# Attention inside a two-layer expert kernel: turning the probabilities in blocks of 128 columns, with values laid out in blocks of heads

## The chip, the cores and the metric

The kernel runs on one NeuronCore of one Trainium2 chip. The metric is the device time of one execution in microseconds. Its engines are named as in the profile: PE (TensorE, the matrix engine; PEld is its weight load), DVE (VectorE), ACT (ScalarE), POOL (GpSimd) and SP (the queue that issues most transfers).

## What is computed

The reference is attention, a dense two-layer part with a leaky activation, and a routed two-layer part of eight experts, one after the other. The change touches attention alone:

```python
batch, n_heads, seq, head_dim = (8, 8, 576, 64)
pool = 8                                   # 8 neighbouring keys and values are averaged: 72 of each
k_p = k.reshape(B, H, Sp, pool, D).mean(axis=3)
v_p = v.reshape(B, H, Sp, pool, D).mean(axis=3)
scores = scale * np.matmul(q, k_p.transpose(0, 1, 3, 2))
attn = np.exp(scores - max); attn = attn / (sum(attn) + 1e-09)
return np.matmul(attn, v_p)
...
h = x @ w_in; g = max(h, 0) + alpha * min(h, 0); x = g @ w_out     # 4608 tokens, 512 -> 2048 -> 512
...                                                                # then each token's best expert, 512 -> 1024 -> 512
```

## The kernel before

All 4608 tokens (8 batches of 576) are worked on in order. Attention goes in 36 steps of 128 queries (`QB`), and the dense part in 9 tiles of 512 tokens (`TT`), so that a tile needs four steps. A step holds rows of one batch, or, where a batch ends in the middle of it (steps 4, 13, 22, 31), of two; `spans(s)` lists them.

A step consists of these parts. `scores` (L740, PE) gives for each of 128 queries the 8 x 72 scores. `row_max`, `shift` (DVE), `exps` (ACT), `row_scale` (DVE) and `norm` (POOL) make probabilities of them, 128 rows by 576 columns, in `prob`. `turn_probs` (L760, PE) turns these by a product with the identity: one for each head, 72 columns wide, into eight blocks of 128 columns on 72 rows (1024 columns, two PSUM banks). `copy_turned` (L1450, ACT) copies them to SBUF (`probt`). `values` (L781, PE) multiplies a head's 72 pooled values (the weights, 72 rows by 64 columns) with its turned probabilities, and a pair of heads fills the two halves of the 128 output rows. `x_out` (L1462, ACT) copies the result and SP stores it; the first four steps keep it on the chip (`first_x_hi`, L1455, and `first_x_lo`, L1119).

The pooled values of a batch (`vp`) come from four loads of 72 rows with two heads each (`load_v`, SP). The eight neighbours are added on DVE (`reduce_values`, L1065: one sum over 1024 columns) for batches 1 and 2 and half of batch 0, and on POOL (`pool_values`, L1756 to L1760: three additions of 512, 256 and 128 columns) for the rest. Two batches' values are held.

The order is written out by hand. The four first steps run before the tiles, as one chain with filler products (L992) between. Then the loop over tiles has 16 slots (f = 0 to 15), each with 12 products of the first layer (L821) and 12 of the second (L837). In four slots of a tile (`VALUES`) stands a step of the next tile: `turn_probs`, the first layer's products of the slot, `values`, `scores` of the following step, then the second layer's. DVE, POOL and SP have the same slots: `k_at` and `v_at` say which chunk of keys and values is loaded and pooled in which. For batch 1 these are slots 0, 2, 3, 4 of the first tile; for batch i + 2 slots 10 to 13 of tile i. Each engine takes its instructions in the order written and waits on semaphores; `values` waits for the copy (`turned_copied`) and, in a step with a new batch, for all of its pooled values (`v_reduced`, `v_pooled`). After the last step, at about 810 us, the routed part follows, with no attention in it.

Of the kernel before, what the change touches and what calls it, by code (L numbers as in the profile page):

```python
# [16 lines left out]
P = 128  # L17
HEADS, SEQ, HD = 8, 576, 64
BATCH = 8
# [3 lines left out]
PAIRS = HEADS // 2  # L23
DM = HEADS * HD
# [81 lines left out]
def constants(nc, sb, sem, A):  # L106

    c = dict(
        ident=sb("ident", [P, P], F32),
        before=sb("before", [P, P], BF16),  # L110
# [8 lines left out]
        slot_i=sb("slot_number_i", [P, NSLOT], I32),  # L119
        table=sb("slot_table", [P, 3, NSLOT], I32),  # L120
# [101 lines left out]
def stages(nc, c, A, x_dram, win_hi, win_lo, wout_hi, wout_lo, y_dram, list_dram, ring, out):  # L222
# [3 lines left out]
    with ExitStack() as ctx:  # L226
# [15 lines left out]
        def share(first, parts, *shape):  # L242
# [5 lines left out]

        sizes = [QBUFS * PAIRS * QB, SEQ, 2 * PAIRS * KEYS, 2 * POOL * HD, 2 * HEADS * HD, 2 * HEADS * KEYS,
                 HEADS * QB, PAIRS * QB]  # L250
# [4 lines left out]
        v = share(at[3], KEYS, 2, POOL * HD)  # L255
        vp = share(at[4], KEYS, 2, HEADS, HD)
        prob = share(at[5], QB, 2, HEADS, KEYS)
        probt = share(at[6], KEYS, HEADS * QB)
        xo = share(at[7], P, PAIRS, QB)
# [82 lines left out]
        v_first = [sem(f"v_first{i}") for i in range(1, PAIRS)]  # L342
        w_loaded = [sem(f"w_loaded{i}") for i in range(WBUFS)]
        k_summed, v_reduced, v_pooled, v_tree = sem("k_summed"), sem("v_reduced"), sem("v_pooled"), sem("v_tree")
# [39 lines left out]
        v_dram = A["v"].rearrange("(b p) n -> b p n", p=KEYS)  # L384
# [26 lines left out]

        def v_chunk(n):

            if 1 <= n < PAIRS:
                return (g_full[0:KEYS, :, :], emb[0:KEYS, 4:6, :], emb[0:KEYS, 6:8, :])[n - 1]
            return v[:, :, :]

        def v_rows_loaded(n):
            return 1 if n == 0 else n - 2

        def v_by_pool(n):

            return n in (0, 2) or n >= 3 * PAIRS
# [103 lines left out]
        def turned_at(s):  # L527
            return y_ps[0:KEYS, 0:2, :] if s < FIRST and s % 2 else att[0:KEYS, :, :]

        def probt_at(s):  # L530
            return g_full[0:KEYS, :, :].rearrange("p a n -> p (a n)") if s < FIRST and s % 2 else probt[:, :]
# [19 lines left out]
        def _(sp):  # L551
# [128 lines left out]
            for n in range(1, PAIRS):  # L680
                load_v(n)
# [1310 lines left out]
```

## Time and profile before

| | us |
|---|---|
| median of 3 runs (range) | 1438.87 (1436.43 to 1439.27) |
| the profiled execution | 1435.18 |
| its span | 1433.5 |
| PE busy in the span | 1415.5 |
| PEld busy | 1166.3 |
| DVE, ACT, POOL busy | 794.9, 606.1, 686.3 |

The span runs from the first to the last instruction of the profiled execution. A busy PE is one in which at least one product is under way; products overlap, so that the duration of one is longer than the time from one to the next. An f32 product has two records in the trace (two passes), a transpose and an fp32r product one. A form as 128*72 is the rows and columns of the weights.

### The profile page before, as it was taken

To read this page: it belongs to the slowest core of one execution; us is meant where nothing else is said; L and a number is where in the kernel's file an instruction comes from. 1 tells how busy PE (TensorE), PEld (TensorE's weight loads), DVE (VectorE), ACT (ScalarE), POOL (GpSimd) and SP (SyncE) were. 2 spreads that over 40 slices of the span, in tenths; PEclk is the share of its full clock that TensorE was granted. 3 is DMA by queue.
4 is the path that set the end of the run, shared out by engine and by line. 5 is a ranking of instruction groups with operands and counts; after the bars stand their busy time and mean duration, and the time that the engine had idled before them with its cause. 6 is when DMAs were issued, how large, how long until landed. Compare 5 with 4: busy or idle time off the path is not lost.

```text
span 1433.5 us, 21529 instructions
## 1 busy us (share of the span) xinstructions
PE 1415.5 (99%) x7469; PEld 1166.3 (81%) x7469; DVE 794.9 (55%) x1498; ACT 606.1 (42%) x938; POOL 686.3 (48%) x613
## 2 busy tenths in 40 slices
PE   8999999999999999999999999999999999999997
PEld 7888888888888888888888888888888878887876
DVE  7656677676776767766666576680002810056660
ACT  5333332222232232232322222544676666766664
POOL 4552244253253352352232243475666766678773
PEclk9999999999999999999999999999999999999999
DMA  8544131131131230221110122354333963469641
GB/s 251 166 116 155 39 100 62 26 115 45 46 95 44 56 115 30 71 68 30 60 45 15 38 88 60 110 175 128 89 87 89 218 185 94 87 143 248 146 115 27
DMA packets 145478, 138.90 MB, mean 97 GB/s; under 512 B 87900, under 2 KB 104284, under 8 KB 145248
## 3 DMA queue, kind: packets, MB, share of 16 engines
q1 hardware_dynamic: 59200, 99.20, 22.1%
q10 hardware_dynamic: 78144, 19.41, 8.5%
q0 software_dynamic: 8032, 18.93, 4.2%
q8 instruction: 65, 1.06, 0.3%
q14 instruction: 37, 0.30, 0.1%
HBM read 92.34 MB, written 29.43 MB: 85 GB/s over the span
## 4 chain that ended last, share of the span: by engine, by line
PE 91%; DVE 4%; ACT 2%; DMA 1%; issue 1%; POOL 1%; SPq 0%; ACTq 0%; DVEq 0%; POOLq 0%
PE y_ps L837 26%; PE h_ps L821 25%; PE y_ps L977 15%; PE y_ps L943 15%; PE h_ps L781 3%; PE step_ps L740 2%; PE step_ps L760 2%; PE h_ps L955 1%; DVE weight_parts L1264 1%; DMA y_rows<-g_full 1%; DVE weight_parts L1259 1%; DVE rank_in_list L1204 0%; ACT L1431 0%; DMA y_rows<-in_k 0%; DVE shared L1054 0%
## 5 line engine op out<-in xcount | busy, mean ns | idle before, releaser
L1775 POOL TENSOR_TENSOR g_lo<-g_full,g_hi 128x512 fp32r<-128x512 f32 x144 | 193.1, 1341 | 514.9 <-ACT g_hi L1474 514.9
L821 PE MATMUL h_ps<-x_hi_in,weight_parts 128*128 128x512 f32 x1144 | 376.2, 392 | 0.0
L837 PE MATMUL y_ps<-weight_parts,g_hi 128*128 128x512 f32 x1152 | 359.6, 393 | 0.3 <-POOL g_lo L1775 0.3
L1474 ACT ACTIVATE g_hi<-g_full 128x512 fp32r<-128x512 f32 x144 | 91.1, 632 | 517.0 <-PE y_ps L837 413.7
L821 PEld LDWEIGHTS h_ps<-x_hi_in,weight_parts 128*128 128x128 f32 x1144 | 214.8, 188 | 43.8
L837 PEld LDWEIGHTS y_ps<-weight_parts,g_hi 128*128 128x128 f32 x1152 | 213.1, 188 | 45.7 <-POOL g_lo L1775 0.7
L943 PE MATMUL y_ps<-weight_parts,x_hi_in 128*128 (+1 forms) x1032 | 242.1, 390 | 1.3 <-DVE weight_parts L1264 0.7
L943 PEld LDWEIGHTS y_ps<-weight_parts,x_hi_in 128*128 128x128 f32 x1032 | 193.2, 188 | 42.3 <-issue 2.5
L837 PE MATMUL y_ps<-weight_parts,g_lo 128*128 128x512 f32 x576 | 224.6, 390 | 0.0
L821 PE MATMUL h_ps<-x_lo_in,weight_parts 128*128 128x512 f32 x572 | 222.8, 390 | 0.0
L1131 DVE TENSOR_SCALAR g_full<-h_ps,alpha 128x512 f32<-128x512 f32 x144 | 107.5, 747 | 194.7 <-PE h_ps L821 192.3
L1150 DVE CUSTOM_DVE_ANT_0 junk<-y_rows,emb_all 128x512 bf16<-128x512 f32 x256 | 183.5, 764 | 0.0
L1259 DVE CAST weight_parts<-shared 128x1024 fp32r<-128x1024 f32 x29 | 33.5, 1154 | 268.3 <-PE y_ps L943 268.3
L977 PE MATMUL y_ps<-weight_parts,x_lo_in 128*128 (+1 forms) x528 | 130.4, 396 | 1.5 <-POOL x_lo_in L1854 1.5
L837 PEld LDWEIGHTS y_ps<-weight_parts,g_lo 128*128 128x128 f32 x576 | 108.1, 188 | 23.0
L821 PEld LDWEIGHTS h_ps<-x_lo_in,weight_parts 128*128 128x128 f32 x572 | 107.5, 188 | 21.4
L977 PEld LDWEIGHTS y_ps<-weight_parts,x_lo_in 128*128 128x128 f32 x528 | 98.3, 189 | 21.6 <-issue 1.9
L977 PE MATMUL y_ps<-weight_parts,g_hi 128*128 (+1 forms) x336 | 105.8, 396 | 0.0
L1134 DVE SCALAR_TENSOR_TENSOR g_full<-h_ps,g_full 128x512 f32<-128x512 f32 x144 | 99.5, 691 | 4.9
L1847 POOL TENSOR_TENSOR x_hi_in<-shared,x_hi_in 128x512 fp32r<-128x512 f32 x43 | 62.1, 1445 | 66.1 <-ACT x_hi_in L1600 56.1
L1829 POOL DMA_INDIRECT out_rows_dram<-y_rows,slot_entry x43 | 53.3, 1239 | 47.5 <-ACT y_rows L1622 37.6
L977 PEld LDWEIGHTS y_ps<-weight_parts,g_hi 128*128 128x128 f32 x336 | 61.5, 188 | 11.8
(231 smaller groups left out, 1763.8 us busy)
## 6 DMA issues: line engine op xcount, KB each, us to landing
shared<-in_w SPq DMA_DIRECT2D x8, 2048.0 KB, 10.0
emb_all<-in_w SPq DMA_DIRECT2D x8, 2048.0 KB, 9.3
y_dram<-y_rows SPq DMA_DIRECT2D x9, 1024.0 KB, 4.3
shared<-in_q SPq DMA_DIRECT2D x34, 256.0 KB, 2.9
shared<-in_v SPq DMA_DIRECT2D x29, 288.0 KB
x_dram<-shared SPq DMA_DIRECT2D x32, 256.0 KB, 3.2
y_rows<-x_dram SPq DMA_DIRECT2D x32, 256.0 KB, 3.4
shared<-in_k SPq DMA_DIRECT2D x26, 288.0 KB, 2.8
```

Source lines behind the costliest of these rows:

```text
L821: mm = pe.matmul(h_ps[:, f % 2, :], w[:, k, f * P:(f + 1) * P], x[:, k, :], start=(n == 0), stop=(n == 3 * DC - 1))
L837: mm = pe.matmul(y_ps[:, j, :], a[:, f % 2, j * P:(j + 1) * P], w[:, f, :], start=(f == 0 and n == 0), stop=(f == FC - 1 and n == 2))
L943: mm = pe.matmul(hr_ps[:, h, :], x[:, n % 2, k, :], wt(part, k * EF + h * 512), start=(k == 0 and t == 0), stop=(k == DC - 1 and t == 2))
L977: mm = pe.matmul(o_ps[n % 2], ht_part(n, f // HALF, hp)[:, f % HALF, :], wt(part, f * DM), start=(step == 0 and t == 0), stop=(step == EFC ...
L1131: dve.tensor_scalar(g_full[:, f % 2, :], h_ps[:, f % 2, :], 0.0, c["alpha"][:, f:f + 1], ALU.min, ALU.mult).then_inc(h_neg, 1)
L1134: dve.scalar_tensor_tensor(out=g_full[:, f % 2, :], in0=h_ps[:, f % 2, :], scalar=0.0, in1=g_full[:, f % 2, :], op0=ALU.max, op1=ALU.add). ...
L1150: dve.tensor_tensor_reduce(dot_junk[n % 2], y[:, j, :], emb[:, e, :], 1.0, 0.0, ALU.mult, ALU.add, logit[:, j, e:e + 1]).then_inc(dotted, 1)
L1259: dve.tensor_copy(ring[:, unit, 0, cols], src[:, cols]).then_inc(e_w_hi, 1)
L1474: act.activation(gh[:, f % 2, :], g_full[:, f % 2, :], ACT.Copy).then_inc(gh_done, 1)
L1775: pool.tensor_tensor(gl[:, f % 2, :], g_full[:, f % 2, :], gh[:, f % 2, :].bitcast(F32), ALU.subtract).then_inc(gl_done, 1)
L1829: pool.indirect_dma_start(out=out, out_offset=bass.IndirectOffsetOnAxis(ap=slot_entry[:, v, 0:1], axis=0), in_=yb[:, n % 2, :], in_offset= ...
L1847: pool.tensor_tensor(xt_lo[:, n % 2, :, :], xt, xt_hi[:, n % 2, :, :].bitcast(F32), ALU.subtract).then_inc(x_lo_cols, 1)
```

## The change

The 576 columns of probabilities are treated as one row of 576, and turned in four blocks of 128 columns and one of 64, so that head h's keys stand on rows 72h to 72h + 71 of the 576 turned rows. The host gives q and k in an order of heads in which the columns of the scores are those of the heads 0 to 7, and v as one matrix of 576 rows (head, key) by 64 x 8. Values are pooled in five chunks of 128 rows (the last of 64, `VLAST`), and each chunk's sum (`v_sum`) is then spread into one or two blocks of 128 columns, multiplied with a table of ones and zeros (`own`, made by POOL at the start) so that a row has its values in its own head's half of the columns and zeros in the other. A pair p of heads is then two products over the rows of the chunks p and p + 1, added up in PSUM, each with weights of 128 columns, in place of two products with weights of 64 columns each. `turned_copied` counts two copies a step (512 columns on 128 rows, 128 columns on 64 rows). The fifth load of a batch has slot 1 of the first tile, or slot 14 of a later one. As built, the transpose of 64 columns is placed on a 128 by 64 part of the array and the product over 64 rows on a 64 by 128 part, as the products of L781 (128 by 64) and L740 (64 by 128) of before are.

The core of the diff:

```diff
         def turned_at(s):
-            return y_ps[0:KEYS, 0:2, :] if s < FIRST and s % 2 else att[0:KEYS, :, :]
+            bank = y_ps if s < FIRST and s % 2 else att
+            return bank[:, 0, :], bank[0:VLAST, 1, 0:QB]
...
         def v_at(i, f):
-            if i == 0 and f in (0, 2, 3, 4):
-                return PAIRS + max(f - 1, 0)
-            if i <= BATCH - 3 and 10 <= f <= 13:
-                return PAIRS * (i + 2) + f - 10
+            if i == 0 and f < VC:
+                return VC + f
+            if i <= BATCH - 3 and 10 <= f < 10 + VC:
+                return VC * (i + 2) + f - 10
             return None
+
+        def spread(engine, n, m):
+
+            rows, blocks = v_height(n), v_blocks(n)
+            wide = [rows, blocks.stop - blocks.start, 2, HD]
+            return engine.tensor_tensor(vp[0:rows, (n // VC) % 2, blocks, :].rearrange("p k (i d) -> p k i d", i=2),
+                                        v_sum[0:rows, m, :].unsqueeze(1).unsqueeze(1).to_broadcast(wide),
+                                        c["own"][0:rows, blocks, :].unsqueeze(3).to_broadcast(wide), ALU.mult)
...
-                out = turned_at(s)
-                for h in range(HEADS):
-                    mm = pe.transpose(out[:, h // 4, (h % 4) * QB:(h % 4 + 1) * QB],
-                                      prob_at(s)[:, h, :], c["ident"][0:QB, 0:QB])
-                mm.then_inc(turned, 1)
+                main, last = turned_at(s)
+                rows = prob_at(s).rearrange("q h n -> q (h n)")
+                for n in range(VC - 1):
+                    pe.transpose(main[:, n * QB:(n + 1) * QB], rows[:, n * P:(n + 1) * P], c["ident"][0:QB, 0:QB])
+                pe.transpose(last, rows[:, (VC - 1) * P:], c["ident"][0:QB, 0:QB]).then_inc(turned, 1)
...
-                turned_probs = probt_at(s)
+                main, last = probt_at(s)
                 for p in range(PAIRS):
                     for b, first, end in spans(s):
-                        for i in range(2):
-                            h = 4 * i + p
-                            mm = pe.matmul(out[HD * i:HD * (i + 1), p * QB + first:p * QB + end], vp[:, b % 2, 2 * p + i, :],
-                                           turned_probs[:, h * QB + first:h * QB + end], start=True, stop=True)
+                        for n in (p, p + 1):
+                            rows = VLAST if n == VC - 1 else P
+                            x = last[:, first:end] if n == VC - 1 else main[:, n * QB + first:n * QB + end]
+                            mm = pe.matmul(out[:, p * QB + first:p * QB + end], vp[0:rows, b % 2, p + n, :], x,
+                                           start=(n == p), stop=(n > p))
...
             def reduce_values(n):
...
+                m = v_dve_count(n)
+                dve.wait_ge(v_reduced, m - 1)
+                dve.tensor_reduce(v_sum[0:rows, 0, :], v_chunk(n).rearrange("p (d j) -> p d j", j=POOL),
+                                  AX_X, ALU.add).then_inc(v_summed, 1)
+                dve.wait_ge(v_summed, m)
+                if m == 1:
+                    dve.wait_ge(c["own_ready"], 3)
                 if b >= 2:
                     dve.wait_ge(av_done, steps_through(b - 2))
-                dve.tensor_reduce(vp[:, b % 2, h:h + 2, :], v_chunk(n).rearrange("p h (d j) -> p h d j", j=POOL),
-                                  AX_X, ALU.add).then_inc(v_reduced, 1)
+                spread(dve, n, 0).then_inc(v_reduced, 1)
...
+            reduce_values(4)
```

On PE, a plain step in the tile loop. L760 and L781 are the transposes and the values of before, L740 the scores, L821 and L837 the two layers (`step_ps` and `h_ps` are PSUM, `shared` holds probabilities and values; sizes are the output's rows by columns). Before:

```order
L760 MATMUL step_ps<-ident,shared 72x128 x8
L821 MATMUL h_ps<-x_hi_in,weight_parts 128x512
L821 MATMUL h_ps<-x_lo_in,weight_parts 128x512
...
L781 MATMUL h_ps<-shared 64x128 x8
L740 MATMUL step_ps<-shared 128x72 x8
L837 MATMUL y_ps<-weight_parts,g_hi 128x512 x2
```

The same place on PE now (L796 and L797 are the transposes, L817 the values, L775 the scores, L857 and L873 the layers):

```order
L796 MATMUL step_ps<-ident,shared 128x128 x4
L797 MATMUL step_ps<-ident,shared 64x128
L857 MATMUL h_ps<-x_hi_in,weight_parts 128x512
L857 MATMUL h_ps<-x_lo_in,weight_parts 128x512
...
L817 MATMUL h_ps<-shared 128x128 x8
L775 MATMUL step_ps<-shared 128x72 x8
L873 MATMUL y_ps<-weight_parts,g_hi 128x512 x2
```

Eight transposes have become five; the eight products of values stay eight, at the same place, with an output twice as high.

On DVE, at the start: the row scale of step 2, the sums of values that DVE makes for batch 0, and the scale and norm of step 3. Before:

```order
L1102 TENSOR_REDUCE row_sum<-shared 128x8
L1106 TENSOR_SCALAR row_sum<-row_sum 128x8
L1109 RECIPROCAL row_scale<-row_sum 128x8
L1065 TENSOR_REDUCE shared<-g_full 72x128
L1065 TENSOR_REDUCE shared<-emb_all 72x128
L1106 TENSOR_SCALAR row_sum<-row_sum 128x8
L1109 RECIPROCAL row_scale<-row_sum 128x8
L1092 TENSOR_TENSOR y_rows<-y_rows,row_scale 128x576
```

The same place on DVE now (L1101 is the sum, L577 the spread):

```order
L1144 TENSOR_REDUCE row_sum<-shared 128x8
L1148 TENSOR_SCALAR row_sum<-row_sum 128x8
L1151 RECIPROCAL row_scale<-row_sum 128x8
L1101 TENSOR_REDUCE shared<-g_full 128x64
L577 TENSOR_TENSOR shared<-shared,own_columns 128x256
L1101 TENSOR_REDUCE shared<-emb_all 128x64
L577 TENSOR_TENSOR shared<-shared,own_columns 128x256
L1101 TENSOR_REDUCE shared<-emb_all 64x64
L577 TENSOR_TENSOR shared<-shared,own_columns 64x128
L1148 TENSOR_SCALAR row_sum<-row_sum 128x8
L1151 RECIPROCAL row_scale<-row_sum 128x8
L1134 TENSOR_TENSOR y_rows<-y_rows,row_scale 128x576
```

Two instructions have become six, ahead of the scale and norm of step 3.

## Rows read from the trace of the kernel before

**Rows 1.** Page, parts 1 and 2: busy us (share) and instructions; granted clock by slice.

```profile
PE 1415.5 (99%) x7469; PEld 1166.3 (81%) x7469; DVE 794.9 (55%) x1498; ACT 606.1 (42%) x938; POOL 686.3 (48%) x613
PEclk9999999999999999999999999999999999999999
```

**Rows 2.** Chain of waits, 36 to 90 us: start us, us, what.

```profile
55.07 1.08 PE h_ps L781 x32
...
71.05 0.87 PE step_ps L760 x8
71.92 2.75 PE h_ps L821 x12
74.67 1.02 PE h_ps L781 x16
75.69 1.05 PE step_ps L740 x16
76.74 2.95 PE y_ps L837 x12
79.69 2.72 PE h_ps L821 x12
```

**Rows 3.** Groups of PE by form: rows*columns of weights, output | busy us, mean ns.

```profile
L781 PE MATMUL h_ps<-shared 72*64 72x128 f32 x480 | 32.8, 279 | 0.6 <-DVE x_lo_in L1119 0.6
...
L955 PE MATMUL h_ps<-ident,g_full 128*128 128x128 f32 x196 | 29.3, 277 | 2.9 <-ACT g_full L1536 2.8
```

**Rows 4.** Groups of PEld (weight loads) by form: busy us, mean ns.

```profile
L781 PEld LDWEIGHTS h_ps<-shared 72*64 72x64 f32 x608 | 29.7, 137 | 12.3 <-issue 10.2 <-ACT shared L1450 2.1
...
L857 PEld LDWEIGHTS y_ps<-emb_cols,shared 128*128 128x128 f32 x32 | 4.0, 191 | 0.2
```

**Rows 5.** Waits of PE and of PEld: us in total, times, longest us.

```profile
PE h_ps L955 <- ACT g_full L1536: 2.8, 1, 2.8
```

```profile
PEld h_ps L781 <- issue: 10.2, 28, 0.8
```

**Rows 6.** Chain of waits, 0 to 36 us: start us, us, what.

```profile
21.80 1.05 PE h_ps L781 x16
...
23.86 0.59 ACT x_hi_in L1455
...
25.31 1.10 PE h_ps L781 x16
26.41 1.12 PE h_ps L781 x16
...
27.55 0.61 ACT x_hi_in L1455
...
28.20 1.21 PE h_ps L792 x4
```

**Rows 7.** Timelines of PEld at 922 us and of PE at 1010 us.

```profile
922.86 0.97 PEld L857 LDWEIGHTS y_ps<-emb_cols,shared 128*128 128x128 f32 x8
```

```profile
1010.57 0.60 PE L955 MATMUL h_ps<-ident,g_full 128*128 128x128 f32 x4
```

**Rows 8.** Timeline of DVE: sums of values in the first tile.

```profile
41.46 1.21 DVE L1065 TENSOR_REDUCE shared<-shared 72x128 f32<-72x1024 f32 x1
...
46.44 1.22 DVE L1065 TENSOR_REDUCE shared<-shared 72x128 f32<-72x1024 f32 x1 [1.30 <-DMA shared<-in_v]
...
51.59 1.22 DVE L1065 TENSOR_REDUCE shared<-shared 72x128 f32<-72x1024 f32 x1 [0.75 <-DMA shared<-in_v]
```

**Rows 9.** Groups of POOL, ACT and DVE: busy us, mean ns | idle before, releaser.

```profile
L1775 POOL TENSOR_TENSOR g_lo<-g_full,g_hi 128x512 fp32r<-128x512 f32 x144 | 193.1, 1341 | 514.9 <-ACT g_hi L1474 514.9
...
L1756 POOL TENSOR_TENSOR shared<-shared 72x512 f32<-72x512 f32 x21 | 26.7, 1273 | 16.7 <-DMA shared<-in_v 16.7
...
L1758 POOL TENSOR_TENSOR shared<-shared 72x256 f32<-72x256 f32 x21 | 12.9, 614 | 1.6
L1760 POOL TENSOR_TENSOR shared<-shared 72x128 f32<-72x128 f32 x21 | 9.0, 427 | 1.6
```

```profile
L1450 ACT ACTIVATE shared<-step_ps 72x1024 f32<-72x1024 f32 x34 | 34.2, 1006 | 2.7 <-PE step_ps L760 2.2 <-PE h_ps L781 0.5
```

```profile
L1134 DVE SCALAR_TENSOR_TENSOR g_full<-h_ps,g_full 128x512 f32<-128x512 f32 x144 | 99.5, 691 | 4.9
```

More of the change, by code:

```diff
@@ L23 @@
 PAIRS = HEADS // 2
+VC = -(-HEADS * KEYS // P)
+VLAST = HEADS * KEYS - (VC - 1) * P
+VBLOCKS = 2 * PAIRS
+assert VC == PAIRS + 1 and 2 * KEYS - P == 16
 DM = HEADS * HD
@@ L109, in constants @@
         ident=sb("ident", [P, P], F32),
+        own=sb("own_columns", [P, VBLOCKS, 2], F32),
         before=sb("before", [P, P], BF16),
@@ L254, in stages @@
         ksum = share(at[2], P, 2, PAIRS, KEYS)
[L255 to L259, printed above, removed]
+        v = share(at[3], P, POOL * HD)
+        vp = share(at[4], P, 2, VBLOCKS, 2 * HD)
+        v_sum = share(at[5], P, 2, HD)
+        prob = share(at[6], QB, 2, HEADS, KEYS)
+        probt = share(at[7], P, VC * QB)
+        xo = share(at[8], P, PAIRS, QB)
         mx = sb("row_max", [QB, 2, HEADS], F32)
@@ L341, in stages @@
         k_first = [sem(f"k_first{i}") for i in range(1, PAIRS)]
-        v_first = [sem(f"v_first{i}") for i in range(1, PAIRS)]
+        v_first = [sem(f"v_first{i}") for i in range(1, VC)]
         w_loaded = [sem(f"w_loaded{i}") for i in range(WBUFS)]
+        v_summed = sem("v_summed")
         k_summed, v_reduced, v_pooled, v_tree = sem("k_summed"), sem("v_reduced"), sem("v_pooled"), sem("v_tree")
@@ L410, in k_kt, with v_height, v_blocks @@
             return 1 + n // PAIRS if n < 2 * PAIRS else n - 5
+        def v_height(n):
+            return VLAST if n % VC == VC - 1 else P
         def v_chunk(n):
-            if 1 <= n < PAIRS:
-                return (g_full[0:KEYS, :, :], emb[0:KEYS, 4:6, :], emb[0:KEYS, 6:8, :])[n - 1]
-            return v[:, :, :]
+            if 1 <= n < VC:
+                return (g_full[:, 0, :], emb[:, 4, :], emb[:, 6, :], emb[0:VLAST, 5, :])[n - 1]
+            return v[0:v_height(n), :]
+        def v_blocks(n):
+            c = n % VC
+            return slice(max(2 * c - 1, 0), min(2 * c, VBLOCKS - 1) + 1)
         def v_rows_loaded(n):
-            return 1 if n == 0 else n - 2
+            return 1 if n == 0 else n - (VC - 2)
         def v_by_pool(n):
-            return n in (0, 2) or n >= 3 * PAIRS
+            return n in (0, 2) or n >= 3 * VC
         def v_pool_count(n):
@@ L634, in tile @@
                     n = v_at(i, f)
-                    if n is not None and n + 1 < BATCH * PAIRS:
+                    if n is not None and n + 1 < BATCH * VC:
                         load_v(n + 1)
@@ L679, in _ @@
             load_q(3)
-            for n in range(1, PAIRS):
+            for n in range(1, VC):
                 load_v(n)
@@ L1057, in reduce_values @@
             def reduce_values(n):
-                b, h = n // PAIRS, 2 * (n % PAIRS)
-                if 1 <= n < PAIRS:
+                b, rows = n // VC, v_height(n)
+                if 1 <= n < VC:
                     dve.wait_ge(v_first[n - 1], 16)
@@ L1448, in copy_turned @@
                 elif s == 1:
-                    act.wait_ge(v_reduced, v_dve_count(1))
-                act.activation(probt_at(s).rearrange("p (b n) -> p b n", b=2), turned_at(s),
-                               ACT.Copy).then_inc(turned_copied, 1)
+                    act.wait_ge(v_summed, v_dve_count(1))
+                for into, bank in zip(probt_at(s), turned_at(s)):
+                    act.activation(into, bank, ACT.Copy).then_inc(turned_copied, 1)
             def first_x_hi(s):
@@ L1965, in columns @@
     def columns(x, step):
-        x = np.asarray(x).transpose(0, 2, 1, 3).reshape(TOK // step, step, PAIRS, P)
+        x = np.asarray(x)[:, [PAIRS * i + p for p in range(PAIRS) for i in range(2)]]
+        x = x.transpose(0, 2, 1, 3).reshape(TOK // step, step, PAIRS, P)
         return x.transpose(0, 2, 3, 1)
@@ L1971 @@
     k = np.ascontiguousarray(columns(inputs["k"], SEQ)).reshape(BATCH * PAIRS * P, SEQ)
[L1972 removed]
+    v = np.asarray(inputs["v"]).reshape(BATCH, HEADS, KEYS, POOL, HD).transpose(0, 1, 2, 4, 3)
     arrays = {
```

77 lines of the change are left out of this document (49 added, 28 removed).

## The prediction

> **What bounds the kernel now.** I read the page's shares first: TensorE is busy 99% of the 1433.5 us span, the others 42 to 55%, and the granted clock is in its highest tenth in every slice [rows 1]. A busy share doesn't yet say that TensorE sets the end, so the chain of waits comes next. In the stretch in which attention runs beside the first expert layer (36 to 810 us) it is nothing but TensorE rows that touch each other [rows 2]. The longest wait that TensorE has anywhere is 2.8 us, far behind attention [rows 5]; GpSimd stands idle 514.9 us before its g_lo work, and so has room [rows 9]. What the change adds to TensorE between 36 and 810 us is therefore added to the time one for one, and what it takes away is won. Only the start (up to 28 us) is a chain across engines [rows 6].
>
> **How long one product takes now.** There are 36 steps of 128 queries. A plain step has 8 products of values, and the trace has 16 records, since an f32 product runs as two passes; they take 1.02 us on the chain [rows 2]. The form is 72*64: each uses half of the array's columns, and the two heads of a pair go to different halves. 16 records in 1.02 us is 64 ns each, although one lasts 279 ns [rows 3] and its weight load 137 ns [rows 4]. So they run in pairs: 8 pairs of passes by about 109 ns is 0.87 us, and 0.15 us is left over. A pass that needs the whole array can't be half of such a pair. What does it cost alone? The nearest rows are L857 (128*128, f32 in two passes, only 8 moving columns): (0.97 - 0.19) / 7 = 0.111 us from one weight load to the next [rows 4, 7]; and L955 (128*128, 128 moving columns, a transpose): (0.60 - 0.28) / 3 = 0.107 us [rows 3, 7]. Few moving columns don't make it shorter, so the 128 weight columns set it. I take 0.111 us for a pass.
>
> **The change, term by term.**
> (a) Transposes. Before: eight of 72 columns, 0.87 us, 109 ns each. After: four of 128 and one of 64 columns, 5 x 0.109 = 0.55 us, by itself 0.33 us less. But the one of 64 columns uses half of the array. Changes between full and part use have a price in the trace: 0.15 us on entering (1.02 - 0.87 in the values; the scores have about the same, 1.05 - 8 x 0.111), and on coming back the 12 products of L837 take 2.95 us where 2.72 us is usual, 0.23 us [rows 2]. The queue's own waits agree: the weight loads of L781 come late by 10.2 us in 28 steps [rows 5]. With the switch: 0.55 + 0.15 + 0.20 = 0.90 us, 0.03 more than before. Bounds: -0.33 (nothing is paid, as by the transposes of 72 columns, after which L821 takes 2.75) to +0.05.
> (b) Values in a plain step. Still 16 passes, but each on the full array, the last two on 64 rows. 16 x 0.111 = 1.78 us. The entry into part use moves from the scores to those last two, so values and scores together are 1.78 + 0.15 + 0.89 = 2.82 us, before 1.02 + 1.05 = 2.07: +0.75 us. Bounds: +0.70 (0.107 a pass) to +0.92 (a second switch is paid).
> (a) and (b) over the 28 plain steps behind the first four: 28 x 0.78 = +21.8 us.
> (c) Four steps hold two batches. There the same number of instructions is doubled by halving the columns to 64: before 32 records in 1.08 us [rows 2], which the pairs and the short columns allowed. After: 32 passes whose weights are 128 columns wide, and by the L857 rows 64 moving columns save nothing: 3.55 us. The 64-row products now come twice, with a return in between: 0.50 us. Less the 0.15 us that the scores no longer pay: 3.55 + 0.50 - 0.15 - 1.08 + 0.03 = +2.85 us, four times = +11.4 us. Bounds: 8 (no switches) to 12.
> (d) The first four steps. The path is values, copy, x_hi, values, values, x_hi, first layer [rows 6]. VectorE now has three chunks, each a sum and a multiplication, in place of two sums: a sum of 512 elements is about half of 1.21 us, 0.65; the multiplication of 256 about half of L1134's 691 ns, 0.4 [rows 8, 9]; 0.65 x 3 + 0.4 x 2 + 0.25 = 3.0 us, where it was 2.3. So the first values product starts at about 22.2 instead of 21.8 us. Then four products at 1.93, one group of transposes at 0.9, and x_hi 0.61: 22.2 + 7.7 + 0.9 + 0.7 = 31.5 us, where L792 starts at 28.2 now [rows 6]. +3.4 us, 2 to 4.5.
> (e) What other work hides. Building the zero-and-one table is three small GpSimd operations before its first chunk of values, for which it waits on a DMA anyway. GpSimd per batch: before 4 x (1.27 + 0.61 + 0.43) = 9.2 us; after five chunks of half the width, 5 x (0.65 + 0.33 + 0.3) = 6.4, plus multiplications of 128 or 256 elements, 2.7: 9.1 us, beside 514.9 us of idle time [rows 9]. ScalarE: one copy of 1024 columns (1006 ns [rows 9]) becomes one of 512 and one of 128, about 0.6 + 0.25, beside the 2.75 us of first-layer products that TensorE runs before it wants the copy. Loads of values move the same bytes, in 40 pieces for 32. In the first tile VectorE does a batch in slots 0 to 4, each load waiting for the sum before; a load came 1.30 and 0.75 us late already, and the last sum, at 51.59, is wanted at 55 us [rows 2, 8]. The new fifth one uses a slot that was free. I count 0, up to 2.
> Sum: 21.8 + 11.4 + 3.4 = 36.6 us. The profiled execution took 1435.18 us (1.7 of it around the span), so its like would be 1471.8. That run is 3.7 us below the median of 1438.87; on the median it is **1475 us**.
>
> **The rivals.**
> 1. Only the passes cost, the new part-array instructions switch for nothing. For it: the 72-column transposes pay none. Against: every half-array group in the trace does. Per plain step -0.33 + 0.75 = +0.42, x 28 = 11.8; split steps 3.55 - 1.08 - 0.33 = 2.14, x 4 = 8.6; start 2.5: +23 us, **1462 us**.
> 2. The values come late. Five loads in sequence in the first tile, at some 3.8 us from a sum's end (41.46 + 1.21) to the next one's start (46.44) [rows 8], hold TensorE before its fifth step, and the longer VectorE list delays the start more: 5 us on top, **1481 us**.
> 3. A pass takes about 80 ns instead of 111. Then plain steps 16 x 0.081 + 0.15 + 0.89 - 2.07 + 0.03 = +0.30, x 28 = 8.4; split 2.59 + 0.35 - 1.08 + 0.03 = 1.89, x 4 = 7.6; start 1.5: +17.5 us, **1456 us**. The page on TensorE's gap would give this.
> 4. **Faster**: a full-array pass costs its moving columns and not its weights. L837 moves 512 columns in 2.72 / 12 = 0.227 us, so 128 would be 0.057 us. With no switches paid, a plain step is 0.91 - 1.02 - 0.33 = -0.44, x 28 = -12.3, split ones 1.82 - 1.08 - 0.33 = +0.41, x 4 = +1.6, start -1: -12 us, **1427 us**. It decides below 0.075 us a pass, where 28 x (16p - 1.35) + 4 x (32p - 1.41) is zero. Against it: L857 with 8 columns would then not take 0.111.
>
> **How the numbers follow.** Forecast 60%, its own range 1469 to 1481. Rival 1: 20%. Rival 2: 9%. Rival 3: 4%. Rival 4: 4%, and 3% for costs that cancel to within 0.2% (2.9 us, about what a measurement of this kernel can tell from no change). The range of 8 in 10 takes in rival 1, the lower bounds, and the switch bounds above: 1460 to 1484. Faster 4%, same 3%, slower 93%.
>
> **What would show it.** After the change a plain step's values should be 16 records in 1.9 us, 111 ns from one to the next, the split steps' 32 in about 4.0 us; the transposes 0.7 us and the first-layer group after them 2.95 instead of 2.75; the scores 0.9 instead of 1.05. The first L792-like product should start near 31.5 us, and everything behind 810 us should be as before, only later. I would be wrong if the weight loads of the full-array values come closer than 100 ns, or if TensorE shows a wait on VectorE or a load at its fifth step.

## The result, and the profile after

| | before | after |
|---|---|---|
| median, us (range, 4 runs each) | 1438.09 (1436.43 to 1439.27) | 1468.22 (1465.79 to 1469.62) |
| the profiled execution's span | 1433.5 | 1467.8 |
| first layer's first product starts (L792, L828) | 28.2 | 34.6 |
| last product of values starts | 804.4 | 833.2 |

The changed kernel is slower: the ratio is 1.0209, with a 95% interval of 1.0191 to 1.0227, or 30.1 us on the medians. The prediction was 1475 us in a range of 1460 to 1484. The direction and the range held. The forecast was 6.8 us too high, just outside the 1469 to 1481 that it gave itself, and about as far from the result as its first rival (1462 us, 6.2 too low).

The span grew by 34.3 us, the medians by 30.1. The table shows where the difference between these two lies: attention ends 28.8 us later, while the routed part, which the change does not touch, took 505.6 us from the router's last product in the one trace and 510.9 in the other; traced again, the changed kernel took 507.0 there. The attention part repeats to some hundredths of a us per step from trace to trace. So what follows argues from stretches of traces up to 835 us, and takes only the whole from the medians.

The page of the kernel after: its busy times and the costliest groups of the changed lines (columns: busy us, mean ns of one, idle us before). They answer to [rows 1, 3, 4]:

```profile
PE 1444.1 (98%) x7361; PEld 1203.0 (82%) x7361; DVE 783.2 (53%) x1514; ACT 596.7 (41%) x974; POOL 690.0 (47%) x658
...
L817 PEld LDWEIGHTS h_ps<-shared 128*128 128x128 f32 (+1 forms) x608 | 76.4, 192 | 10.4 <-DVE shared L577 3.0
L817 PE MATMUL h_ps<-shared 128*128 128x128 f32 (+2 forms) x608 | 81.7, 282 | 2.7 <-DVE shared L577 2.7
```

TensorE's busy time grew by 28.6 us, and its share is 98% for 99%: the attention part is still bound by it. The duration of one product, 282 ns, is nearly that of before, 279 [rows 3]. What changed can't be seen in durations. It shows in the distance from one to the next.

The chain of waits of the kernel after, a step with two batches and the plain one after it (start, duration, what; to set beside [rows 2]):

```profile
58.72 2.76 PE h_ps L857 x12
61.48 3.82 PE h_ps L817 x31
65.30 0.02 PE step_ps L775
65.32 0.09 PE h_ps L817
65.42 0.90 PE step_ps L775 x15
66.31 2.94 PE y_ps L873 x12
...
80.14 0.44 PE step_ps L796 x4
80.58 0.11 PE step_ps L797
80.69 2.77 PE h_ps L857 x12
83.45 1.83 PE h_ps L817 x15
85.28 0.11 PE step_ps L775
85.39 0.03 PE h_ps L817
85.43 0.85 PE step_ps L775 x14
86.28 2.94 PE y_ps L873 x12
```

Read the plain step by subtraction. Transposes take 0.44 + 0.11 = 0.55 us, before 0.87. The group after them takes 2.77, before 2.75. Values and scores run from 83.45 to 86.28, 2.83 us, where they took 2.07. That is -0.32 + 0.02 + 0.76 = +0.46 us a step, and the distance from one plain step to the next agrees: 19.98 us, before 19.53. The step with two batches has 3.93 us of values (3.82, 0.02, 0.09), before 1.08.

The start, in the chain of waits of the kernel after (to set beside [rows 6]):

```profile
18.92 0.92 DVE shared L577
...
20.66 1.28 DVE shared L577
...
22.74 0.30 DVE shared L577
...
23.08 5.97 PE h_ps L817 x32
...
29.75 4.17 PE h_ps L817 x32
...
34.59 1.20 PE h_ps L828 x4
```

L577 is VectorE's multiplication that spreads a chunk of values. The same 32 passes, the values of two steps, take 5.97 us the first time and 4.17 the second. Here the forecast was 3 us too low, and two experiments are about it.

### The profile page after: what moved, and what is told of

It is laid out like the page before. It is cut to its first block, busy times and chain, and to the rows that moved or that the text cites. A ratio compares the mean times of both kernels' runs of the same rounds, so it can differ in the third digit from the quotient of the medians.

```text
span 1467.8 us, 21465 instructions
## 1 busy us (share of the span) xinstructions
PE 1444.1 (98%) x7361; PEld 1203.0 (82%) x7361; DVE 783.2 (53%) x1514; ACT 596.7 (41%) x974; POOL 690.0 (47%) x658
## 3 DMA queue, kind: packets, MB, share of 16 engines
q8 instruction: 64, 1.05, 0.3%
## 4 chain that ended last, share of the span: by engine, by line
PE 91%; DVE 2%; DMA 2%; issue 1%; ACT 1%; POOL 1%; ACTq 0%; POOLq 0%; DVEq 0%; SPq 0%
PE y_ps L873 27%; PE h_ps L857 26%; PE y_ps L1013 14%; PE y_ps L979 13%; PE h_ps L817 5%; PE step_ps L775 2%; PE h_ps L991 1%; PE step_ps L796 1%; DVE weight_parts L1306 1%; DMA y_rows<-g_full 1%; DMA g_full<-shared 1%; DVE weight_parts L1301 1%; DMA shared<-y_dram,slot_entry 0%; POOL list_dram L1829 0%; PE h_ps L1028 0%
## 5 line engine op out<-in xcount | busy, mean ns | idle before, releaser
L857 PE MATMUL h_ps<-x_hi_in,weight_parts 128*128 128x512 f32 x1144 | 377.3, 393 | 0.0
L873 PE MATMUL y_ps<-weight_parts,g_hi 128*128 128x512 f32 x1152 | 359.8, 393 | 0.4 <-POOL g_lo L1822 0.3
L857 PEld LDWEIGHTS h_ps<-x_hi_in,weight_parts 128*128 128x128 f32 x1144 | 214.8, 188 | 44.8
L873 PEld LDWEIGHTS y_ps<-weight_parts,g_hi 128*128 128x128 f32 x1152 | 213.0, 188 | 46.0 <-POOL g_lo L1822 0.7
L873 PE MATMUL y_ps<-weight_parts,g_lo 128*128 128x512 f32 x576 | 224.3, 389 | 0.0
L857 PE MATMUL h_ps<-x_lo_in,weight_parts 128*128 128x512 f32 x572 | 222.7, 389 | 0.0
L873 PEld LDWEIGHTS y_ps<-weight_parts,g_lo 128*128 128x128 f32 x576 | 108.1, 188 | 22.9
L857 PEld LDWEIGHTS h_ps<-x_lo_in,weight_parts 128*128 128x128 f32 x572 | 107.5, 188 | 21.5
L1013 PEld LDWEIGHTS y_ps<-weight_parts,x_lo_in 128*128 128x128 f32 x528 | 99.9, 193 | 22.3 <-issue 1.9
L817 PEld LDWEIGHTS h_ps<-shared 128*128 128x128 f32 (+1 forms) x608 | 76.4, 192 | 10.4 <-DVE shared L577 3.0
L817 PE MATMUL h_ps<-shared 128*128 128x128 f32 (+2 forms) x608 | 81.7, 282 | 2.7 <-DVE shared L577 2.7
```

The costliest lines, as they stand in the source:

```text
L817: mm = pe.matmul(out[:, p * QB + first:p * QB + end], vp[0:rows, b % 2, p + n, :], x, start=(n == p), stop=(n > p))
L857: mm = pe.matmul(h_ps[:, f % 2, :], w[:, k, f * P:(f + 1) * P], x[:, k, :], start=(n == 0), stop=(n == 3 * DC - 1))
L873: mm = pe.matmul(y_ps[:, j, :], a[:, f % 2, j * P:(j + 1) * P], w[:, f, :], start=(f == 0 and n == 0), stop=(f == FC - 1 and n == 2))
L1013: mm = pe.matmul(o_ps[n % 2], ht_part(n, f // HALF, hp)[:, f % HALF, :], wt(part, f * DM), start=(step == 0 and t == 0), stop=(step == EFC ...
```

## Experiments

**The theory** is that of the prediction: a pass of values whose weights need all 128 columns costs about 0.11 us, however few columns it moves, while passes in opposite halves of the array run in pairs and cost half of that each. The rivals: the number or the order of the instructions costs, or the waits at the changes between whole and part of the array do.

**1. Half-array products, but not in pairs (`apart`)** (kernel before, one loop exchanged):

```diff
-                for p in range(PAIRS):
-                    for b, first, end in spans(s):
-                        for i in range(2):
+                for i in range(2):
+                    for p in range(PAIRS):
+                        for b, first, end in spans(s):
```

> The kernel before with one loop turned: in a step's values all products of the left halves come first, then all of the right halves, so that neighbours never use different halves. Same products, same weights of 64 columns, same results. Theory 1 (the changed kernel lost the overlap of two halves, and a pass alone costs its 128 moving columns, 109 ns, like the 72-column transposes): 16 x 0.109 + 0.15 = 1.9 us in a plain step for 1.02, +0.87 x 28 = 24; the split steps have 64 moving columns, 54 ns a pass, so 1.8 us for 1.08, +0.7 x 4 = 3; the start +4. About +31 us, 1469. Theory 2 (only the width of the weight, 128 columns, costs; the order doesn't matter): no change, 1438. A third, that the engine overlaps passes from far apart in its queue, also gives no change.

Measured: 1453.78 us (1451.22 to 1456.79), before in the same comparison 1440.15, ratio 1.0097, interval 1.0062 to 1.0133. Both expectations miss. The chain of waits of this kernel, and the weight loads and products of the same step (timeline; the last number is how many):

```profile
800.37 1.51 PE h_ps L781 x16
801.88 1.04 PE step_ps L740 x16
...
800.30 1.58 PE L781 MATMUL h_ps<-shared 72*64 72x128 f32 x16
```

Values take 1.51 us where they took 1.02; a step is 0.48 us longer. I had expected no pairs at all, 16 single passes. The starts inside the group say what happened. The first five passes start 160, 110, 109 and 109 ns apart. Then one starts 6 ns after its predecessor, one 103 ns later, and five more follow at 51 to 58 ns. The last four are again 109 ns apart. These sixteen starts are two rows of eight: one at 0, 160, 270, 379, 488, 597, 706 and 815 ns, the other at 494, 655, 764, 873, 982, 1091, 1200 and 1310. A pass with nobody in the other half thus comes every 109 ns, as the theory has it. But both halves were at work in the middle, although the program listed all left halves first. The reading that fits is that TensorE started products of the free half ahead of three queued passes for the busy one. The trace does not name the half of a pass, so this is argued and not shown. The edit shows one part of the theory, that without pairs a pass costs 109 ns, and that a pair need not stand next to each other in the program.

The steps with two batches show a second thing. There a half-array pass moves 64 columns, and the chain of this kernel has

```profile
55.73 1.83 PE h_ps L781 x32
```

That is 57 ns a pass, as the theory had it (54 ns, 1.8 us). So an f32 pass with 64 columns of weights costs 109 ns with 128 moving columns and 57 with 64.

**2. All 128 columns, with the data of before (`wide`)** (kernel before; both heads' weights in one product over 72 rows; it leaves out the zeros, so that its output is not the reference's):

```diff
-                            mm = pe.matmul(out[HD * i:HD * (i + 1), p * QB + first:p * QB + end], vp[:, b % 2, 2 * p + i, :],
-                                           turned_probs[:, h * QB + first:h * QB + end], start=True, stop=True)
+                            mm = pe.matmul(out[:, p * QB + first:p * QB + end],
+                                           vp[:, b % 2, 2 * p:2 * p + 2, :].rearrange("p h n -> p (h n)"),
+                                           turned_probs[:, h * QB + first:h * QB + end], start=(i == 0), stop=(i == 1))
```

> The kernel before, in which each of the eight products of values takes the weights of both heads of its pair, 128 columns on 72 rows, and writes all 128 output rows, the second added to the first. Transposes, copies, pooling, loads and the start's other work are those of before. It leaves out the zeros, so each head's output holds its neighbour's part too; the time is that of the form. Theory 1: a full-array pass costs 111 ns whatever it moves, because 128 weight columns have to be loaded. Plain steps 1.78 us for 1.02, +0.76 x 28 = 21.3; split steps 3.55 for 1.08, +2.5 x 4 = 9.9; start +4: +35 us, 1473. Rival: a pass costs its moving columns, then the split steps take 54 ns a pass, 1.8 us, and the sum is +28 us.

Measured: 1488.0 us (1486.56 to 1493.78), ratio 1.0349, interval 1.0307 to 1.0392. A plain step's values take 1.79 us and the step is 0.77 us longer; it is this edit alone that makes the cost, with the same eight products over the same 72 rows. In the steps with two batches the passes move 64 columns and, while the clock is full, still start 112 ns apart. Beside the 57 ns of `apart`, it is the 128 columns of weights that set this. The Trainium skill, TensorE: Matmul & The Clock Gate, LDWEIGHTS, says that the time of a weight load goes by its columns and not by its rows; for 128 columns its figure makes an estimate of 107 ns. The trace agrees for the distance between passes at the full clock: 1.79 / 16 = 112 ns with 72 rows, and 112 ns with 128 rows in the kernel after. At the lower clock level they start 213 to 215 ns apart.

The total is 13 us above what I expected by the medians. By the spans of the two traces it is 18.6 (53.6 us for 35), and the trace says where it stands. In the routed part TensorE has one wait of 9.3 us on VectorE's weight_parts (L944), which the edit can reach only through the different values that it hands on; this is argued and not shown. The rest, 3 x 3.1 us, stands in three of the four steps with two batches. The chain of waits of this kernel around one, and the granted clock there (windows: us, their length, busy us and count of PE, PEld, DVE, ACT, POOL, then the clock as a share of full speed, DMA share, GB/s):

```profile
274.00 4.08 PE h_ps L781 x32
278.08 1.92 PE step_ps L740 x16
279.99 4.66 PE y_ps L838 x12
...
274.00:277.00 3.00, 3.00 (x28) 3.00 (x28) 1.44 (x2) 0.00 (x0) 0.00 (x0) 0.96 0.02 5
277.00:280.00 3.00, 3.00 (x23) 2.75 (x22) 0.00 (x0) 0.60 (x1) 0.00 (x0) 0.50 0.00 0
280.00:284.00 4.00, 4.00 (x10) 3.16 (x11) 3.34 (x8) 0.00 (x0) 0.00 (x0) 0.55 0.54 131
```

Scores take 1.92 us for 1.05, and the second layer's group 4.66 for 2.95. The clock is at 0.50 of full, its lower level of 1.2 GHz, although TensorE did not stand idle: the clock fell 3 us into these dense passes with 64 moving columns each (the passes start 213 to 215 ns apart from 276.8 us on). The same stretch of the kernel after keeps the clock:

```profile
280.00:284.00 4.00, 4.00 (x30) 3.39 (x28) 2.98 (x7) 0.63 (x2) 0.00 (x0) 1.00 0.39 98
```

It has 32 passes of 64 moving columns there too, over 128 rows and with small gaps around the pairs on 64 rows. The gaps are not the reason: `full_last` below has the same 32 passes over 128 rows without them (3.52 us) and keeps its clock at all four of these steps. What is left is the 72 rows for 128, the values themselves, or the moment at which the step comes; this kernel keeps its clock at the first of the four. Why stays open.

**3. What a full-array transpose costs (`turns8`)** (kernel after, three transposes repeated):

```diff
-                for n in range(VC - 1):
+                for n in (0, 1, 2, *range(VC - 1)):
```

> The changed kernel with its first three 128-column transposes of each step done twice into the same place, eight in all as before the change. Theory: five transposes in place of eight are worth 3 x 0.109 = 0.33 us a step, all on the path: 32 x 0.33 = 10.5 and about 1 in the start, +11 us on the changed kernel's 1468, so 1479. Rival (transposes hide beside other work): no change, 1468.

Measured: 1472.09 us (1470.78 to 1475.99), ratio 1.0227, interval 1.0193 to 1.0262. I had expected 1479: the medians differ by only 3.9 us from those of the kernel after, in other runs, and the spans of the two traces by 6.4. The stage decides: a plain step takes 20.29 us for 19.98, and from the first layer's first product to the last values it is 808.4 us for 798.7, so +9.7 us, near the 11 of the theory; the routed part of this trace is 3.7 us shorter. The chain of waits of this kernel:

```profile
101.26 0.76 PE step_ps L796 x7
102.02 0.11 PE step_ps L797
102.13 2.77 PE h_ps L857 x12
```

0.76 - 0.44 = 0.32 us for three, 107 ns each, and 2.77 after them in either kernel. Eight transposes of this form cost 0.87, as the eight of 72 columns did. The 0.32 us that the change saves a step are three transposes and nothing else.

**4. No product on 64 rows (`full_last`)** (kernel after; the last chunk's products run on 128 rows, with zeros in the 64 behind it):

```diff
-                            rows = VLAST if n == VC - 1 else P
+                            rows = P
...
+            pool.memset(vp[VLAST:P, :, VBLOCKS - 1, :], 0.0).then_inc(own_ready, 1)
+            pool.memset(probt[VLAST:P, (VC - 1) * QB:VC * QB], 0.0).then_inc(own_ready, 1)
+            pool.memset(g_full[VLAST:P, 1, 0:QB], 0.0).then_inc(own_ready, 1)
```

> The changed kernel with the last chunk's product on 128 rows (rows 64 to 127 of values and of probabilities are zeros set once), so that no values product uses a part of the array; results as before. Theory: entering a 64-row part costs 0.15 us and leaving it 0.2. In a plain step the entry only moves back to the scores: values 1.98 to 1.80 us, scores 0.89 to 1.05, no gain. In a split step two entries and one return go, of which one entry comes back: 0.35 us x 4 = 1.4 us. Sum -1.5 us, 1466.5. Rival (no price, or the switch was hidden): values stay at 0.111 us a pass in both, no change.

Measured: 1461.2 us (1460.43 to 1463.95), ratio 1.0161, interval 1.0126 to 1.0196. From the first layer to the last values it is 796.9 us for 798.7, -1.7 where 1.5 was expected; the rest of the difference between the medians lies behind it, where this trace has 503.8 us for 510.9. The chain of waits of this kernel:

```profile
61.39 3.52 PE h_ps L819 x32
64.91 1.05 PE step_ps L775 x16
...
83.09 1.78 PE h_ps L819 x16
84.88 1.04 PE step_ps L775 x16
85.92 2.94 PE y_ps L875 x12
```

Values and scores of a plain step are 1.78 + 1.04 = 2.82 us, the same as the 2.83 of the kernel after: the change from whole to half moves from the last values to the first scores, as step (b) has it. The step with two batches loses 0.3 us, since the change back between its pairs is gone. 3.52 / 32 is 110 ns again, with 64 columns moved instead of 128.

**5. The start: is it the idle time? (`warm`)** (kernel after, 24 filler products more):

```diff
             turn_probs(2)
+            keep_busy(24, h_ps[:, 1, 0:P])
             values(0, h_ps[:, 0, :])
```

> The changed kernel with 24 more filler products between the transposes of step 2 and values(0), in the 2.7 us in which TensorE stands idle there. In the changed kernel values(0) and values(1) take 5.97 us for 32 passes from 23.08 us on, at a granted clock of 0.68 of full between 23 and 26 us and 0.75 between 26 and 29. If the idle time before them makes the clock fall (the theory), the clock stays at full here, the 32 passes take 32 x 0.112 + 0.3 = 3.9 us, and the first product of the expert layer starts 1.5 to 2 us earlier, at about 32.8 instead of 34.6 us. If they are slow because of the weights or of POOL's work (the rival), they stay at about 6 us. The whole time moves by 0.1%, less than the routed part varies between runs, so the trace decides.

Measured: 1465.66 us (1462.36 to 1469.68), ratio 1.0181, interval 1.0145 to 1.0217, beside 1467.47 (1465.47 to 1470.01) of the kernel after in the same comparison; these two can't be told apart by their times. Their traces can. The windows of the kernel after, and then the same of this kernel:

```profile
22.00:23.00 1.00, 0.00 (x0) 0.00 (x0) 0.93 (x3) 0.00 (x0) 0.00 (x0) 1.00 0.38 86
...
24.00:25.00 1.00, 1.00 (x8) 1.00 (x7) 0.74 (x2) 0.00 (x0) 0.00 (x0) 0.54 0.93 229
25.00:26.00 1.00, 1.00 (x5) 0.77 (x4) 0.00 (x0) 0.00 (x0) 0.00 (x0) 0.50 0.85 325
26.00:27.00 1.00, 1.00 (x5) 0.78 (x4) 0.00 (x0) 0.62 (x2) 0.00 (x0) 0.50 0.01 2
```

```profile
25.00:26.00 1.00, 1.00 (x8) 0.76 (x7) 0.07 (x1) 0.25 (x1) 0.00 (x0) 1.00 0.91 300
26.00:27.00 1.00, 1.00 (x11) 1.00 (x10) 0.00 (x0) 1.00 (x4) 0.00 (x0) 1.00 0.32 122
```

In the kernel after TensorE stands idle from 20.4 to 23.1 us, and about 1 us after it has gone on the granted clock is at 0.5, its lower level (1.2 GHz), for some 3 us. All five traces of the kernel after without fillers in this gap (with `turns8`, `full_last`, `port` and the second one of the kernel after) have the low clock here, from some point between 22.0 and 24.1 us on; the two with them (this one and `both`) don't. With fillers in the gap it stays full, and the 32 passes take 4.42 us for 5.97, 1.55 less. The first layer starts at 33.36 us for 34.59, 1.2 us earlier where I had expected 1.5 to 2. The theory holds, with one correction: I had expected 3.9 us for the passes. The starts of this kernel's passes show what is missing. 112 ns is the distance between full passes, but around each pair of passes on 64 rows it is 204, 214, 202 and 213 ns, 0.39 us in excess where full passes stand on both sides.

**6. The start: is it GpSimd beside VectorE? (`port`)** (kernel after, one wait on POOL):

```diff
             norm(2)
+            pool.wait_ge(v_reduced, v_dve_count(VC - 1))
             w_lo(0)
```

> The changed kernel, but POOL waits with its first w_lo conversion (20.39 to 21.65 us) until VectorE has spread the last chunk of values of batch 0. If VectorE's multiplications are held up by POOL's operation beside them (the theory; 0.91 and 1.27 us there, 0.42 elsewhere), the one of 1.27 us takes 0.4 to 0.5 here and the first values product starts about 0.8 us earlier, at 22.3 us; the 0.91 one, which runs beside POOL's norm, stays. If it is slow of itself, nothing moves. The first product of the expert layer moves by at most 0.8 us, less if w_lo, which now starts 1 us later, is wanted before it.

Measured: 1466.91 us (1461.29 to 1470.76), ratio 1.0184, interval 1.0145 to 1.0224. The timeline of VectorE and GpSimd, first in the kernel after, then in this one:

```profile
20.39 1.26 POOL L1818 TENSOR_TENSOR weight_parts<-emb_all,weight_parts 128x512 fp32r<-128x512 f32 x1 [0.83 <-ACT weight_parts L1509]
...
20.66 1.27 DVE L577 TENSOR_TENSOR shared<-shared,own_columns 128x256 f32<-128x256 f32 x1
```

```profile
19.52 0.91 DVE L577 TENSOR_TENSOR shared<-shared,own_columns 128x256 f32<-128x256 f32 x1
...
21.25 0.42 DVE L577 TENSOR_TENSOR shared<-shared,own_columns 128x256 f32<-128x256 f32 x1
...
22.85 1.27 POOL L1818 TENSOR_TENSOR weight_parts<-emb_all,weight_parts 128x512 fp32r<-128x512 f32 x1 [2.71 <-DVE shared L577]
...
23.12 1.61 DVE L1134 TENSOR_TENSOR y_rows<-y_rows,row_scale 128x576 f32<-128x576 f32 x1
```

With GpSimd's conversion out of the way the multiplication takes 0.42 us for 1.27. The one left beside GpSimd's norm stays at 0.91, and the operation that now runs beside the conversion (L1134, 0.76 us in the kernel after) takes 1.61. In the kernel after the first two multiplications end 0.28 us after GpSimd's operation ends (18.40 + 1.15 = 19.55 and 19.83; 21.65 and 21.93): they look as if they waited for it. The Trainium skill, SBUF — State Buffer, Terms, has VectorE and GpSimd share a pair of ports, where the loser waits for the whole instruction of the other. The trace agrees in that each of the three ends after GpSimd's operation; but two of them end 0.28 us after it, which is less than their own 0.42 us, and the third 0.61 us after it (24.12 and 24.73), so that part of the work may have been done before. The sums (L1101) with one input beside them keep their 0.64 to 0.70 us. Counted from the row sum ahead of them (L1144, at 17.14 us in the kernel after and 17.73 here), the first values product comes after 5.94 and 5.10 us, so 0.84 us earlier, as the theory had it. The first layer starts 0.45 us earlier (34.14 for 34.59). TensorE stands idle for only 1.9 us here, and the clock falls all the same (at 22.3 us).

**7. The three mends together (`both`)** (5, 6 and 4):

> The changed kernel with three edits: the fillers before values(0), POOL's wait before w_lo(0), and the last chunk's products on 128 rows with zeros in the rows behind its 64, so that the products of values run on the full array alone. Theory: the attention stage is 1.7 us shorter from the rows and the start 2 to 2.5 us shorter, about 4 us in all, 1464 us where the changed kernel takes 1468; still 1.8% slower than before, since 16 full-array passes a step stay. A rival in which the products of values cost their present time because of waits at the switch would give 1450 or less.

Measured: 1462.03 us (1459.26 to 1464.91), ratio 1.0168, interval 1.0129 to 1.0206; all its runs lie below all of the kernel after beside it. The chain of waits of this kernel:

```profile
23.09 3.57 PE h_ps L819 x32
...
27.21 3.69 PE h_ps L819 x32
...
31.58 1.21 PE h_ps L830 x4
```

3.57 us is 32 passes of 112 ns and nothing else. From the start of the exponentials (11.67 us here, 11.57 in the kernel after, 11.85 before) the first layer starts after 19.9 us, where the kernel after has 23.0 and the kernel before 16.4. So of the 6.7 us that the change adds at the start by this count, 3.1 are mended. Of the 3.6 that stay, 3.0 are passes: 3.57 + 3.69 us, where the kernel before takes 1.05 to 1.12 a step, 4.3 in all. The whole kernel stays 1.7% slower than before: the sixteen passes a step are untouched by any of it. The rival here, 1450 us or less, falls; 1464 was expected. The kernel before is still the best of all that ran.

**8. The kernel after once more (`after_again`):**

> The changed kernel unedited, timed beside the three others so that they have a common base: 1468 us, ratio to before 1.021 within 0.002, 5.97 us for values(0) and values(1), and 19.98 us for a plain step. Where the runs of one kernel differ by more than 1 us, the difference should lie behind 835 us, in the routed part.

Measured: 1467.47 us, ratio 1.0207, interval 1.0171 to 1.0244; 5.94 us for the first two steps' values, 19.98 for a plain step; last values at 833.0 us (833.2). Its span is 4.2 us shorter than that of the first trace, and 4.0 of these lie behind the router's last product (507.0 for 510.9 us). So most of what medians of these kernels differ by beyond their attention stage comes from there.

## Why the prediction was right, and where it was not

| step of the prediction | predicted, us | measured, us |
|---|---|---|
| (a) and (b), 28 plain steps | +21.8 (28 x 0.78) | +12.6 (28 x 0.45) |
| of it (a), a step | +0.03 | -0.30 |
| of it (b), a step | +0.75 | +0.76 |
| (c) four steps with two batches | +11.4 | +9.5 (4 x 2.38) |
| (d) start | +3.4 | +6.4 |
| (e) hidden work | 0 | +0.1 |
| attention, sum | +36.6 | +28.6 (28.8 by the last values) |

**(b) held**, and it is what makes the kernel slower. Values and scores of a plain step were to take 2.82 us and take 2.83; the passes are 112 ns apart, predicted 111. The number came from products with eight moving columns, L857 [rows 4, 7], and carried over to 128 and to 64 columns, where the passes are 110 to 112 ns apart too. `wide` made the same cost in the kernel before with no other part of the change, and `apart` 0.48 us of it by taking away pairs. So rivals 3 (80 ns) and 4 (57 ns) fall. That the 128 columns of weights set the 0.111, the prediction had read from L857 alone; the steps with two batches show it (57 ns with 64 columns of weights in `apart`, 112 with 128 in `wide`). In a plain step the 128 moving columns cost 109 ns by themselves, and what is lost is the pairing of the halves. For rival 3 the prediction says that the 81 ns of the Trainium skill were not measured on f32; the section does not say on which type they were, and the 110 to 112 ns here decide.

**(a) failed, and it is the term that was mis-sized.** I charged the transpose of 64 columns 0.35 us for the change between whole and part of the array. It pays nothing that can be seen: L796 and L797 take 0.44 + 0.11 us, and the group behind them 2.77 where 2.95 was foretold; after the transposes of 72 columns it was 2.75 [rows 2]. 28 times 0.33 us is 9.2 us, nearly the whole error in the plain steps. Rival 1 was right in this one claim, and so it comes nearer in the 32 steps of the loop: 11.8 + 8.6 = 20.4 us, forecast 33.2, measured 22.1. It was wrong for the values: the products on 64 rows pay, as in `warm` (204, 214, 202, 213 ns for 112) and in the two-batch steps, 3.93 against 3.52 us in `full_last`. I took one price from groups of products (L740, L781) and used it for a transpose, of which the trace had no example. The text itself named -0.33 as the lower bound. The Trainium skill, TensorEngine Tiling, Key Properties, has every change of mode drain TensorE; this trace agrees for the products on half of the rows and does not for the transpose of 64 columns. The half of the columns alone does not spare it: the products of before on 128 by 64 (L781) do pay on entering, the first starting 319 ns after the last of L821, where those start 224 to 236 ns apart, and the second of the first pair 154 ns later for 103. The trace gives the transpose the form 128*64 too; whether the array in fact worked in halves for it, which the prediction had left open, it does not say.

**(c)** was sized by the same prices. Values and scores were to take 4.05 + 0.90 us and take 3.93 + 0.90; the switches of the products on 64 rows are in both. The rest of the error is again the 0.33 us of (a): 2.85 less 0.33 is 2.52, measured 2.38.

**(d)** was too low by 3.0 us, for three reasons, none of which I had named. (Its own sum, 31.5 less 28.2, is 3.3 and not 3.4.) The clock fell to its lower level after TensorE's 2.7 us of idle time: 1.5 us, by `warm`. The first product started at 23.1 us where I had 22.2, since two of VectorE's multiplications, worth 0.42 us each, waited for GpSimd and took 0.91 and 1.27 (`port` shows it for the second). And the pairs of passes on 64 rows have full passes on both sides in these steps: with the clock at full four steps take 4.42 + 4.17 us (`warm`) where I had 4 x 1.93, 0.9 us more. The transposes gave 0.2 back. The trace of before has the low clock too, from 16.1 to 19.5 us, under fillers and transposes. There it cost nothing to speak of: `apart`, which has the same start without it, goes from its last group of scores to its first values product in 7.15 us, before in 7.20. The idle time was there to see: the same chain of before has 2.55 us of fillers (L992, from 17.07 us on) between its transposes, and the longer VectorE list had to open a gap behind them. I had put the time in and not asked what TensorE does meanwhile.

**(e) held.** Between the first layer's start and the last values TensorE has one gap of 0.12 us (at 55.2 us) that the kernel before has not; the 0.18 us on VectorE's L1090 stand in both. The fifth step's values come without a wait (58.72 + 2.76 = 61.48), although VectorE waited 1.5 us in all for loads of values. Rival 2, values that come late, did not come in the tiles; at the start it did in part.

The errors go in opposite ways, -9.2 and -1.9 against +3.0 and +0.1, and the forecast was closer than its steps. That is luck: with the start as forecast the result would have been some 1465 us, 10 us from the forecast and 3 from rival 1. Of the 30.1 us between the medians some 1.3 are not in the attention part; the routed part varies by more than that from run to run.

## What to carry to other kernels

Count TensorE's slots, not its instructions: here two passes with weights of 64 columns in opposite halves took one slot of 109 ns, and zeros that fill the other half cost a slot of their own. When work is added ahead of a product, look at what TensorE does in that time; a gap of 2.7 us cost another 1.5 through the clock. And take a price for a new form from a row of that form's kind, or keep both ends as forecasts: the price of a switch that products paid was not paid by a transpose.

## What the runs showed of the hardware

- At the full clock an f32 pass with weights of 128 columns starts 110 to 112 ns after the one before, with 64 or 128 moving columns, over 72 or 128 rows; at the clock of 0.5, 213 to 215 ns. In halves they start 6 and 103 ns apart, two in 109.
- With weights of 64 columns and no pass in the other half it is 109 ns with 128 moving columns and 57 to 59 with 64 (`apart`).
- A transpose of 64 columns (128 by 64) behind four of 128 costs its 0.11 us, and the group after it 0.01 to 0.02 us more than before. Products of 128 by 64 (L781) cost some 0.14 us on entering. Two passes on 64 rows between full ones cost 0.39 us beyond their own 0.22.
- In `apart` halves that stand four products (eight passes) apart in the program overlapped: of 16 passes the middle ones start 51 to 58 ns apart, as two rows of starts 109 ns apart would.
- Beside GpSimd's operations on SBUF a VectorE multiplication of two inputs went from 0.42 to 0.91 and 1.27 us, and one of 0.76 to 1.61; sums with one input were not slowed.
- The granted clock fell to 0.5 around the end of a gap of 1.9 to 2.7 us without a product (five traces of five), and in `wide` also 3.0 to 3.7 us into dense passes with 64 moving columns over 72 rows; there it cost 3 us in each of three steps.
